# Attention, experts and feed-forward on one core: phases prepared over more steps, first slots and first step reordered, an unread matmul left out

## What was changed

- The blocks of phases 2 and 3 (counting from 0) are prepared over the six steps before the phase; those of phase 1 still start three steps ahead. Blocks are made in the order 0, 2, 3, 1, 4, 5, 6 on both engines.
- For phase 0 VectorE makes all low parts and all sums (GpSimd made one sum and two low parts). The weights of step 0 are prepared in other slots, their down part in slot 14 and not behind the slots.
- Step 0 takes its products in the order P1, P5, P6, P2, P7, P4, P3; P1 and P5 stand inside slots 15 and 16; ScalarE's work for step 0 is written out in an order of its own, with the keeping of products between block splits.
- The token halves are swapped, so that a block needed first is made of groups that end first.
- The 480-column matmul ahead of each score group, whose result nothing reads, is gone.
- One sigmoid of a single column is run at step 13, and the load of the probabilities is moved ahead.

```diff
-MADE_0 = (0, 2, 1, 3, 4, 6, 5)
-MADE = (0, 1, 2, 6, 3, 4, 5)
-POOL_LOW, DVE_LOW = MADE_0[:2], MADE_0[2:]
+MADE = (0, 2, 3, 1, 4, 5, 6)
+ORDER_0 = ("P1", "P5", "P6", "P2", "P7", "P4", "P3")
+AHEAD = (None, 3, 6, 6)
...
+        def tokens(c):
+
+            return slice(HALF * (1 - c), HALF * (2 - c))
...
         def preparing(g):
 
-            return next(((ph + 1, g - LAST[ph] + 2) for ph in range(3) if -1 <= LAST[ph] - g < 3), (None, None))
+            return next(((ph, g - FIRST[ph] + AHEAD[ph]) for ph in range(1, 4)
+                         if FIRST[ph] - AHEAD[ph] <= g < FIRST[ph] + (ph == 1)), (None, None))
...
@@ gpsimd, slots
-                if slot == 3 + L_X:
+                if slot == 10:
                     sum_weights(0)
-                if slot == 4 + L_X:
+                if slot == 11:
                     low_raw(0)
-                if slot == 5 + L_X:
-                    low_moved(0, 0)
-                if slot == 6 + L_X:
-                    sum_first()
-                if slot == 7 + L_X:
+                if slot == 13:
                     low_sums(0)
-                if slot == 8 + L_X:
-                    low_moved(0, 2)
-            spread_key_maxima(KT)
-            low_down(0)
+                if slot == 14:
+                    low_down(0)
@@ gpsimd, steps
                 ph, part = preparing(g)
-                if part == 3:
-                    low_moved(ph, 4)
+                soon = ph == 1
+                if soon and part == 3:
                     low_moved(ph, 5)
+                    low_moved(ph, 6)
                 if g + 1 < STEPS:
                     sum_weights(g + 1)
+                    if g == 0:
+                        spread_key_maxima(KT)
                     low_raw(g + 1)
...
                 if part == 1:
-                    sum_moved(ph, 2)
+                    low_moved(ph, 2 if soon else 0)
                 if part == 2:
-                    low_moved(ph, 3)
-                    sum_moved(ph, 3)
+                    sum_moved(ph, 4 if soon else 3)
+                if part == 3 and not soon:
+                    sum_moved(ph, 4)
+                if part == 4:
+                    low_moved(ph, 4)
+                if part == 5:
+                    low_moved(ph, 6)
                 if g + 1 < STEPS:
                     low_sums(g + 1)
...
                 if part == 0:
-                    low_moved(ph, 0)
+                    sum_moved(ph, 2)
+                    if soon:
+                        low_moved(ph, 0)
                 if part == 1:
-                    low_moved(ph, 2)
+                    if soon:
+                        sum_moved(ph, 3)
+                        low_moved(ph, 3)
+                    else:
+                        low_moved(ph, 2)
                 if part == 2:
-                    sum_moved(ph, 4)
+                    if soon:
+                        low_moved(ph, 1)
+                        low_moved(ph, 4)
+                    else:
+                        low_moved(ph, 3)
+                if part == 3 and not soon:
+                    low_moved(ph, 1)
+                if part == 4:
+                    low_moved(ph, 5)
                 if g + 1 < STEPS:
                     low_down(g + 1)
-                if part == 0:
-                    low_moved(ph, 1)
-                if part == 1:
-                    low_moved(ph, 6)
@@ scalar, slots and step 0
-                if slot == 4 + L_X:
+                if slot == 11:
                     high_raw(0)
+                if slot == 12:
+                    high_sums(0)
                     high_moved(0, 0)
-                if slot == 6 + L_X:
-                    high_sums(0)
-                if slot == 7 + L_X:
+                if slot == 14:
+                    high_down(0, 0)
+                    high_down(0, 1)
                     high_moved(0, 2)
-                if slot == 10 + L_X:
-                    high_moved(0, 1)
-            for i in MADE_0[3:]:
+                if slot == 16:
+                    keep(0, 0)
+                    high_moved(0, 3)
+            for i in (1, 4, 5, 6):
                 high_moved(0, i)
-            high_down(0, 0)
-            high_down(0, 1)
+            keep(0, 1)
+            high_raw(1)
+            keep(0, 2)
+            high_hidden(0, "C11")
+            exponent(B_GROUPS)
+            high_sums(1)
+            high_hidden(0, "C22")
+            high_hidden(0, "C21")
+            copy_prob_t(B_GROUPS)
+            value_means(KT)
+            high_down(1, 0)
+            high_down(1, 1)
+            high_hidden(0, "C12")
...
+                if g == ATT_OVER:
+
+                    act.wait_ge(snap_done, 3 * g + 3)
+                    nc.scalar.activation(sig[:, 0, 0:1], snap[:, 0, 0:1], ACT.Sigmoid).then_inc(table_in, 1)
+                    act.wait_ge(table_in, 1)
@@ vector
+                if slot == 14:
+                    low_moved(0)
+                    sum_first(1)
+                if slot == 15:
+                    low_moved(2)
             sum_first(2)
             sum_first(3)
             low_moved(3)
+            sum_first(4)
+            low_moved(1)
             low_moved(4)
-            sum_first(4)
+            low_moved(5)
             low_moved(6)
-            low_moved(5)
+            key_maxima(KT)
...
@@ tensor
-                if k < B_GROUPS:
-
-                    nc.tensor.matmul(bank[3][:, 0:GT * KEYS], q_bd[at_set(u)][:, t0, :],
-                                     k_win[at_set(u)][:, t0:t0 + GT, :], start=True, stop=True)
...
+                if slot == 15:
+                    product(0, "P1")
+                if slot == 16:
+                    product(0, "P5")
+            for name in ("P6", "P2", "P7", "P4"):
+                product(0, name)
+            scores(B_GROUPS)
+            product(0, "P3")
+            turn_value_sums(KT)
+            transpose(B_GROUPS)
```

More of the change, by code:

```diff
@@ L215, in attention_moe_ffn @@
         c_done = sem("c_done")
+        table_in = sem("table_in")
         sig_done = sem("sig_done")
@@ L251, in turned, with keys_due @@
             return unit_after(g, 1) if g else [KT]
+        def keys_due(slot):
+            return [1] if slot == GROUPS else [u for u in unit_starting(slot, -1) if u > 1]
         def at_set(u):
@@ L301, in made @@
         def made(g, product):
-            return NP * g + ORDER.index(product) + 1
+            return NP * g + (ORDER if g else ORDER_0).index(product) + 1
+        def tokens(c):
+            return slice(HALF * (1 - c), HALF * (2 - c))
         def block_of(x, j, c):
-            return x[:, 2 * j:2 * j + 2, HALF * c:HALF * (c + 1)]
+            return x[:, 2 * j:2 * j + 2, tokens(c)]
         def moved(ph, i):
@@ L322, in high_parts @@
         def high_parts(ph, i):
-            return NP * ph + (MADE if ph else MADE_0).index(i) + 1
+            return NP * ph + MADE.index(i) + 1
         def low_parts(ph, i):
-            return len(POOL_LOW) + NP * (ph - 1) + MADE.index(i) + 1 if ph else \
-                (POOL_LOW if i in POOL_LOW else DVE_LOW).index(i) + 1
+            return NP * max(ph - 1, 0) + MADE.index(i) + 1
         def x_ready(eng, ph):
@@ L402, in _ @@
             sp.dma_start(cst[:], consts).then_inc(const_in, 16)
+            sp.dma_start(dp[:], probs.rearrange("(p t) e -> p t e", p=P)).then_inc(dp_in, 16)
             load_value_columns(0)
@@ L406, in _ @@
             load_queries(1)
-            sp.dma_start(dp[:], probs.rearrange("(p t) e -> p t e", p=P)).then_inc(dp_in, 16)
             load_value_columns(1)
@@ L448, in _ @@
                 sp.wait_ge(y_taken, 8 * (STEPS - 1) + t + 1)
-                sp.dma_start(out[d, :, SEQ + HALF * c:SEQ + HALF * (c + 1)], xa[1][:, d, HALF * c:HALF * (c + 1)]
-                             ).then_inc(out_done, 16)
+                sp.dma_start(out[d, :, SEQ:][:, tokens(c)], xa[1][:, d, tokens(c)]).then_inc(out_done, 16)
             sp.wait_ge(out_done, 16 * (KT + 8))
@@ L514, in low_down @@
                                         wd_hi[:, g % NWD, :].bitcast(F32), ALU.subtract).then_inc(dnlo_done, 1)
[L516 to L521, removed]
             def low_moved(ph, i):
@@ L539, in sum_moved @@
                 elif n == 2:
-                    pool.wait_ge(t_pool, 4 * ph - 2)
+                    pool.wait_ge(t_pool, 4 * ph - 3)
+                    wait_count(pool, xlo_pool, low_parts(ph - 1, 5) if ph > 1 else 0)
                     a, b = block_of(x, 1, 1), sum_of(ph, 1)
                 elif n == 3:
+                    pool.wait_ge(t_pool, 4 * ph - 2)
                     pool.wait_ge(xlo_pool, low_parts(ph, 2))
@@ L555, in _ @@
                     spread_value_means(u, norm_done, slot - L_NORM + 1)
-                for u in unit_starting(slot, -1):
+                for u in keys_due(slot):
                     spread_key_maxima(u)
-                if slot == 3 + L_X:
+                if slot == 10:
                     sum_weights(0)
```

(138 more changed lines are left out.)

## What the kernel has to compute

```python
def _attn_ref(q, k, v):                       # q, k, v: 2 x 8 x 768 x 64
    block, window = (32, 16)
    k_sum = k.reshape(B, H, nb, block, D).max(axis=3)
    v_sum = v.reshape(B, H, nb, block, D).mean(axis=3)
    ...
    mask_l = np.abs(pos[:, None] - pos[None, :]) < window
    scores_s = scale * np.einsum('bhsd,bhnd->bhsn', q, k_sum) + np.log(block)
    a = softmax(concat([where(mask_l, scores_l, -1e9), scores_s]))
    return a @ concat([v, v_sum])

def _moe_ref(x, domain_probs, w1, w2):        # x: 1536 x 512, 4 experts of 1024
    for e in range(E):
        out += p[:, e:e + 1] * (np.maximum(x @ w1[e], 0.0) @ w2[e])

def _moe2_ref(x, w_in, w_out):                # 512 -> 2048 -> 512
    h = x @ w_in
    return (h * (1.0 / (1.0 + np.exp(-1.702 * h)))) @ w_out

def reference(q, k, v, ...):
    return _moe2_ref(_moe_ref(_attn_ref(q, k, v)))
```

## The kernel as it stood

| | |
|---|---|
| time, median of 3 | 871.56 us (871.52 to 872.74) |
| the profiled execution's own time | 872.22 us |
| its span | 870.4 us |
| TensorE busy | 829.6 us, 95% |
| VectorE / ScalarE / GpSimd busy | 532.2 / 400.1 / 561.2 us |
| mean granted TensorE clock | 0.98 |

### One profiled run, no edit

How to read it: one execution, slowest core, us unless ns; L and a number is a source line. 1 busy time by engine, 2 the same in 40 slices (tenths; PEclk the granted TensorE clock), 3 DMA queues, 4 the chain that set the end, 5 groups by cost and what they waited for, 6 DMA issues and landing times.

```text
span 870.4 us, 13892 instructions
## 1 busy us (share of the span) xinstructions
PE 829.6 (95%) x5032; PEld 809.2 (93%) x5032; DVE 532.2 (61%) x1193; ACT 400.1 (46%) x861; POOL 561.2 (64%) x420
## 2 busy tenths in 40 slices
PE   5975999999999999999999999997999998999998
PEld 3765999999999999899999999997999998999998
DVE  4755556666566566566566665664565654566665
ACT  2654544445444444433344333444455545455441
POOL 3567756566556689757556575799466699556550
PEclk9977999999999999999999999999999999999999
DMA  9971242152111211212213121121112121312102
GB/s 270 290 172 55 91 131 83 49 185 78 49 50 55 110 49 57 107 49 99 66 49 116 49 93 53 49 97 49 49 52 94 49 81 66 121 50 97 49 2 73
DMA packets 26420, 74.72 MB, mean 86 GB/s; under 512 B 14704, under 2 KB 15856, under 8 KB 20208
## 3 DMA queue, kind: packets, MB, share of 16 engines
q1 hardware_dynamic: 26352, 73.84, 26.3%
HBM read 70.66 MB, written 3.17 MB: 85 GB/s over the span
## 4 chain that ended last, share of the span: by engine, by line
PE 81%; POOL 9%; issue 4%; ACT 2%; DVE 2%; DMA 1%; SPq 0%; ACTq 0%; DVEq 0%; POOLq 0%
PE bank L1041 26%; PE bank L1043 26%; PE bank L1042 26%; POOL xb_other_lo L527 2%; PE bank L996 1%; POOL t_late L548 1%; DMA k_win<-k_w 1%; POOL wd_lo L513 1%; PE bank L1033 1%; POOL wu_lo L507 1%; PE bank L1007 1%; POOL prob L470 1%; POOL xb_first_lo L527 1%; POOL stage L492 1%; POOL w_sum L490 1%
## 5 line engine op out<-in xcount | busy, mean ns | idle before, releaser
L860 DVE TENSOR_TENSOR xa<-bank,xa 128x384 f32<-128x384 f32 x352 | 195.8, 557 | 219.2 <-PE bank L1043 214.9
L1041 PE MATMUL bank<-h_hi,wd_hi 128*128 128x384 f32 x768 | 258.1, 336 | 0.1
L1043 PE MATMUL bank<-h_lo,wd_hi 128*128 128x384 f32 x768 | 257.7, 335 | 0.0
L1042 PE MATMUL bank<-h_hi,wd_lo 128*128 128x384 f32 x768 | 257.6, 335 | 0.0
L513 POOL TENSOR_TENSOR wd_lo<-stage,wd_hi 128x1024 fp32r<-128x1024 f32 x48 | 115.0, 2396 | 184.9 <-ACT wd_hi L656 184.9
L695 ACT ACTIVATE h_hi<-bank 128x384 fp32r<-128x384 f32 x192 | 94.4, 492 | 224.5 <-DVE bank L891 176.6
L1041 PEld LDWEIGHTS bank<-h_hi,wd_hi 128*128 128x128 f32 x768 | 145.0, 189 | 1.0 <-issue 1.0
L1043 PEld LDWEIGHTS bank<-h_lo,wd_hi 128*128 128x128 f32 x768 | 145.0, 189 | 0.0
L1042 PEld LDWEIGHTS bank<-h_hi,wd_lo 128*128 128x128 f32 x768 | 145.0, 189 | 0.0
L1041 PE MATMUL bank<-xb_other_hi,wu_hi 128*128 128x384 f32 x336 | 112.4, 334 | 5.7 <-ACT snap L679 5.7
L501 POOL TENSOR_TENSOR wu_lo<-stage,wu_hi 128x1024 fp32r<-128x1024 f32 x48 | 114.9, 2395 | 0.0
(11 more groups left out here) (79 smaller groups left out, 1318.4 us busy)
## 6 DMA issues: line engine op xcount, KB each, us to landing
stage<-weights SPq DMA_DIRECT2D x48, 1024.0 KB, 4.9
k_win<-k_w SPq DMA_DIRECT2D x8, 720.0 KB, 8.9
v_win<-v_w SPq DMA_DIRECT2D x8, 576.0 KB, 8.7
q_bd<-q_t SPq DMA_DIRECT2D x16, 192.0 KB, 9.0
p_bc<-p_rows SPq DMA_DIRECT2D x8, 384.0 KB, 4.8
v_cols<-v_t SPq DMA_DIRECT2D x6, 384.0 KB, 6.5
out<-xa SPq DMA_DIRECT2D x4, 384.0 KB, 7.6
out<-xa SPq DMA_DIRECT2D x8, 192.0 KB, 1.9
```

The costliest lines, as they stand in the source:

```text
L860: nc.vector.tensor_tensor(at, y_bank(g, t), at, ALU.add).then_inc(y_taken, 1)
L1041: nc.tensor.matmul(dst, w_h, a_h, start=first, stop=False, skip_group_check=True)
L1042: nc.tensor.matmul(dst, w_l, a_h, start=False, stop=False, skip_group_check=True)
L1043: return nc.tensor.matmul(dst, w_h, a_l, start=False, stop=last, skip_group_check=True)
```

## A guess before measuring

TensorE was taken to bound the kernel nearly everywhere, idling at the start and phase changes. Gains of 8 us at the start and 12.5 at the phases, 20.5 off 871.56, gave 851.0 us, expected between 843 and 860.

## Timing with the edit

The edit saved 2.5% of the run time.

The kernel after takes 851.0 us (median of 4, 849.43 to 853.17), beside 872.15 us for the kernel before on the same chip: a ratio of 0.9753, 95% interval 0.972 to 0.9787, so 2.1 to 2.8% faster. The profiled execution of the kernel after took 852.29 us.

A forecast was written before the change was run, and what follows sets the result against it.

The forecast's parts named there:

- TensorE idles at the start and at the phase changes, and bounds the rest: Whole kernel: TensorE bounds nearly everywhere; its idling at start and phase changes, where the change acts, yields 20.5 us.
- Six steps instead of four do it: Phase changes: six steps for GpSimd's eleven block operations, with the sigmoid's first use earlier, remove nearly all waiting; 12.5 us.
- The second phase has as many steps as before; count nothing: Change to the second phase: its preparation keeps its number of steps, so no gain was counted.
- 3.5 us of idle time and 1.6 of clock at the fourth phase: Around the fourth phase: 20 us hold 16.47 of work, 3.5 idle; then 4 us at clock 0.61 cost 1.6.
- 1.6 us for the clock behind the fourth phase, 1.5 behind the third: After the third and fourth phase changes: lowered clock costs an estimated 1.5 and 1.6 us, nearly all removable.
- The early sigmoid takes its share of the wait: Phase changes: the sigmoid's first use done earlier helps remove the waits, within the 12.5 us; no size of its own.
- The unread matmul isn't on the path; count nothing: First attention half: TensorE, 14.5 us busy over 12 groups, isn't the bound, so dropping the matmul gains nothing.
- The start gives 8 us: Start: 6 of 8.5 us idle from 65 to 75 us, plus 2 of 5.4 us from GpSimd's block operations before.
- The blocks come one by one from VectorE: Start, 65 to 75 us: VectorE's blocks and the gates following them limit the gain to 6 of 8.5 us.
- The feared clock at 1.2 GHz: First attention half: without the unread matmul TensorE stays slow, costing 15 us there; about 874 us in all; slower 0.04.

## Looking back

### Why the time was forecast well, and which terms were not

The forecast was 851.0 us and the kernel took 851.0 (849.43 to 853.17), but the sum came out right by errors that cancel, which is luck. It took 8 us from the start and 12.5 from the phase changes (its terms there add up to 12.4). The one pair of traces shows 4.0 and 16.0.

The main cause. TensorE bounds the kernel, and it waited wherever GpSimd's eleven block operations of a new phase made the next step's weights late. Taking the phases' preparation alone back to the old code, on GpSimd and ScalarE, with the new start kept, gives 867.62 us instead of 851.0; by the ratios to the kernel before 16 of 21.5 us return. That is the cause of three quarters of the gain. Behind the start, TensorE's waits for the kept product (ScalarE's snap) went from 12.0 us to 0.3, and behind two of these waits the granted clock had fallen, which cost an estimated 3 us more (1.5 and 1.6). In the traces of the two kernels, where the early sigmoid counts too, the phase changes also gained 16.0 us.

- **"TensorE idles at the start and at the phase changes, and bounds the rest": right.** Its wait for the kept product fell from 20.5 us in total to 1.0, and behind the start 0.3 us of waiting is left. The forecast read only the longest wait of the start, 5.6 of the 20.5 us; 8.5 lay there, but its sum didn't use that number.
- **"Six steps instead of four do it": the place was right, the reason only in part.** With three steps ahead (and the phase's first) but the new order the kernel takes 856.28 us, 5.5 more by the ratios. The order of blocks and the places of the operations are worth another 10.5 us by the ratios; in the traces it is 12.2 us, 6.4 of it in waits and an estimated 5 in falls of the clock, which don't come in every execution. No run parts GpSimd's order from ScalarE's. In the old order GpSimd idled 2.29 us for ScalarE's high part of the down weights, and did a block operation of 1.85 us behind its low part, ahead of the next weight sums. Three operations ahead of the down weights leave 0.47 us idle, and nothing stands between the down weights and the sums until the phase's first step, where two block operations still do if there are only three steps ahead.
- **"The second phase has as many steps as before; count nothing": wrong.** It gained 1.6 us in the two traces, and its wait went from 2.2 us to 0.3, by the order and places alone; with the old code back it was 2.1.
- **"3.5 us of idle time and 1.6 of clock at the fourth phase": too little.** The phase gained 7.6 us. The 3.5 us are the longest of three waits for the snap there, 5.1 in all. The third phase, forecast at 4.8 of idle time and 1.5 of clock, gained 6.8.
- **"1.6 us for the clock behind the fourth phase, 1.5 behind the third": right in size.** Behind such a wait the granted clock fell from 1.00 (2.4 GHz) to 0.50 (1.2 GHz) for some microseconds. It doesn't always: at the third phase, after a wait of 3.3 us, it stayed at 1.00 in one profile and fell in another; at the second, after about 2 us, likewise. The kernel after has none of these waits, and its clock is 1.00 from 85 to 840 us.
- **"The early sigmoid takes its share of the wait": right for the kernel before.** There alone it took the wait from 4.8 to 3.3 us and the time by 0.4% (0.14 to 0.64). The Trainium skill's "ScalarE: Activation LUTs", section "What ACT_TABLE_LOAD costs", gives about 1283 ns for the load and 2.66 us with a drain; the trace has 1.28 us for the load, and the 1.5 us of wait that went is nearer to the load alone. In the kernel after it is worth nothing that can be measured: without it the kernel took 850.14 us.
- **"The unread matmul isn't on the path; count nothing": wrong for the kernel after.** In the kernel before, leaving it out changes nothing that can be measured (ratio 0.9995, 0.9974 to 1.0016). Put back into the new start it costs up to 3.5 us (853.68 beside 850.14; 1.9 by the ratios): TensorE is then busy in all of the 25 us from 20 to 45, and the last group's normalization comes 4.3 us later. The trace of before had shown TensorE busy in 20.00 of 20 us from 25 to 45 (the first column of the row below the list), and the forecast overlooked it. That two engines stood near their limit there may be why the matmul's absence shows its worth only beside the new start; that is argued, not shown.
- **"The start gives 8 us": too much.** The first copy of a down product came at 84.4 us before and at 80.4 after, 4.0 us earlier; in three other profiles with the same start it came at 77.4 to 78.1. With the phases put back, the start, the matmul's absence and the early sigmoid together are worth 0.6% (0.4 to 0.8), 5.5 us, of which the sigmoid alone gave 0.4% in the kernel before. The forecast took 6 of the 8.5 us in which TensorE stood still for the kept product and ScalarE's splits. That wait did go, to 0.7 us, but others took its place: 3.7 us for the exponents and a VectorE sum of the second sequence's first group, and 2.8 us for the low part of a block.
- **"The blocks come one by one from VectorE": right, but slower than alone.** Beside GpSimd's split of the down weights one block sum took 3.11 us instead of 0.94. With GpSimd held back the blocks came 3 to 4 us earlier and the time still didn't change (850.03 us): TensorE then waited 2.8 us for the kept product behind the later weight sums, and after it, at a granted clock of 0.50, for the same exponents. The start is bound by several chains of nearly the same length.
- **The feared clock at 1.2 GHz** did come (0.50 from 45 to 50 us, 0.56 to 55), but with the matmul put back it came too, from 50 to 60 us, and the time went down and not up, to 851.0 us. The price that was put on it, about 874 us, is 15 us more less the 12.5 of the phases; the further 1 us in twelve steps isn't in it. It does cost time, later: see the rows below.

TensorE from 25 to 45 us in the kernel before (us, busy us and instructions of TensorE, weight load, VectorE, ScalarE, GpSimd, then clock, DMA share, GB/s):

```profile
25.00:45.00 20.00, 20.00 (x185) 14.97 (x185) 13.63 (x77) 15.75 (x68) 14.21 (x15) 0.92 1.00 286
```

Where some 3 us of the start went, in the kernel after's profile, is its clock. The stretch from 60 to 71 us, in the kernel after and then in the kernel without the early sigmoid, whose start is the same (columns as above):

```profile
60.00:71.00 11.00, 9.52 (x32) 8.39 (x32) 6.56 (x11) 4.26 (x7) 2.73 (x2) 0.55 0.00 1
```

```profile
60.00:71.00 11.00, 6.13 (x33) 5.18 (x33) 9.66 (x22) 6.46 (x16) 3.67 (x3) 0.92 0.10 30
```

32 matmuls took 9.52 us in one and 33 took 6.13 in the other, at a granted clock of 0.55 and 0.92, and they stand in the chain of waits. Here are the scores of the second sequence's first group in both (start us, us, what):

```profile
69.05 1.71 PE bank L1044 x8
```

```profile
66.11 0.90 PE bank L1038 x8
```

From the end of the block chain (61.9 and 61.7 us) to the end of these scores it is 8.9 us in the first and 5.3 in the second, and the first copy comes at 80.4 and 77.4. So the lower clock binds there when it comes. No run shows why it came in one profile and not in the other.

How the start's gain divides between the matmul and the other edits isn't settled: in the kernel before, the matmul's absence alone brings the first copy from 84.4 to 82.0 us and no measurable time; the other edits with the matmul kept bring it to 82.0 as well; both together bring it to 77.4 to 80.4. Profiles of one start differ by up to 3 us. The swapped token halves and the new order of step 0's products were not run by themselves.

### What to carry to other kernels

When an engine off the critical path has extra work to slip into a steady loop, look first for where it idles inside the loop and put the work there, ahead of the wait, and leave as little as you can between the end of one step and the first thing that the next step needs; here that was worth 10.5 us, and more steps 5.5. An instruction that costs nothing when left out may cost time once its neighbours are shortened, so price it again in the new schedule. Sums that come out right may hide errors of either sign: compare fixed events of both traces, stretch by stretch.

### What the hardware showed beyond the forecast

VectorE and GpSimd delay each other when both read two operands from on-chip memory. A VectorE sum took 3.11 us from 51.00 us on, beside GpSimd's low part of the down weights, which itself took 3.07 us instead of its mean of 2.407; the sum ended 0.8 us after GpSimd's operation. With GpSimd held back the same sum takes 0.94 us. The Trainium skill's "SBUF — State Buffer", section "Who interferes with whom", says that a VectorE instruction with two SBUF inputs contends with a GpSimd instruction that reads SBUF, and that the port pair which they share is an exclusive lock. The trace agrees: the sum gets done only once GpSimd's operation is over. VectorE's additions with one operand in a matmul bank keep to a mean of 557 ns in both kernels.
